# Score products on 64-column tiles, and the low parts of the first weight units at other steps and on other engines

### What does this kernel compute?

```python
for t in range(S):
    cur = einsum('bhd,bhe->bhde', u * k[t], v[t])
    y[:, :, t] = einsum('bhd,bhde->bhe', r[t], state + cur)
    state = w * state + einsum('bhd,bhe->bhde', k[t], v[t])
x = y as tokens x 384
h = x @ w_in;   x = maximum(h, 0)**2 @ w_out        # first network
h = x @ w_in2;  out = (h - tanh(h)) @ w_out2        # second network
```

### Which lines change?

- A score is cut into two halves of 64 key columns in place of four quads of 32: 16 matmuls, on array tiles of 64 rows by 64 columns. The halves take 64 or 128 query positions.
- `key_value` of tiles 0 to 3 is cut the same way, 8 matmuls in place of 16. Later tiles keep theirs.
- Unit 2 is split by GpSimd in two halves, as unit 0 was, with `lo1(0)` ahead of them and `lo1(1)` between; `first1(4)` waits for the first half alone, `first1(6)` for both.
- ScalarE makes the high parts of units 4 to 7 at steps 0, 2, 3 and 6 in place of 3, 4, 6 and 7, and does `hi1(0)` and `hi1(1)` ahead of units 2 and 3.
- VectorE makes the low part of unit 4 at step 3 ahead of `act1(6)` (before: step 4), and of unit 5 at step 4 (before: GpSimd, step 6). Unit 6 goes to GpSimd at step 6 (before: VectorE, step 7).
- Clearing the state is shared: ScalarE 1024 columns in place of 1536, GpSimd the other 512.

```diff
-        LO_POOL = [[0, 2, 5, 7], [1, 3, 5, 7]]
+        LO_POOL = [[0, 2, 6, 7], [1, 3, 5, 7]]
...
-        HI1_AT = {3: 4, 4: 5, 6: 6, 7: 7}
-
-        LO1_AT = {2: 3, 4: 4, 6: 5, 7: 6, 9: 7}
+        HI1_AT = {0: 4, 2: 5, 3: 6, 6: 7}
+
+        LO1_AT = {2: 3, 3: 4, 4: 5, 6: 6, 9: 7}
...
+            pool.memset(state_all[:, H * P:], 0.0).then_inc(s_const, 1)
...
-            def split_first():
-                hi, lo = unit_parts(0)
-                pool.wait_ge(*landed(0, 0))
-                pool.tensor_copy(hi, unit_raw(0, 0)).then_inc(s_whi0, 1)
-                pool.wait_ge(s_whi0, 1)
+            def split_lo_halves(n):
+                hi, lo = unit_parts(n)
                 cut = 2 * P
-                pool.tensor_tensor(lo[:, :, 0:cut], unit_raw(0, 0)[:, :, 0:cut], hi[:, :, 0:cut].bitcast(F32),
-                                   ALU.subtract).then_inc(s_lo0, 1)
-                pool.tensor_tensor(lo[:, :, cut:], unit_raw(0, 0)[:, :, cut:], hi[:, :, cut:].bitcast(F32),
+                if n == 0:
+                    pool.wait_ge(s_whi0, 1)
+                else:
+                    pool.wait_ge(s_whi, n)
+                pool.tensor_tensor(lo[:, :, 0:cut], unit_raw(0, n)[:, :, 0:cut], hi[:, :, 0:cut].bitcast(F32),
+                                   ALU.subtract).then_inc(s_lo_half, 1)
+                if n == 2:
+                    lo1(1)
+                pool.tensor_tensor(lo[:, :, cut:], unit_raw(0, n)[:, :, cut:], hi[:, :, cut:].bitcast(F32),
                                    ALU.subtract).then_inc(s_wlo_p, 1)
...
-            split_first()
+            pool.wait_ge(*landed(0, 0))
+            pool.tensor_copy(unit_parts(0)[0], unit_raw(0, 0)).then_inc(s_whi0, 1)
+            split_lo_halves(0)
...
-            split_lo(0, 2)
-            for m in range(LAG):
-                lo1(m)
-                if m == 1:
-                    products(TPB + 1)
+            lo1(0)
+            split_lo_halves(2)
+            products(TPB + 1)
+            lo1(2)
...
-            act.activation(state_all.rearrange("p (h t) -> p h t", t=P),
-                           ident.unsqueeze(1).to_broadcast([P, B * PAIRS * 2 * D // P, P]),
-                           ACT.Copy, scale=0.0).then_inc(s_stz, 1)
+            act.activation(state_all[:, 0:H * P].rearrange("p (h t) -> p h t", h=H),
+                           ident.unsqueeze(1).to_broadcast([P, H, P]), ACT.Copy, scale=0.0).then_inc(s_stz, 1)
+            hi1(0)
             split_hi(0, 2)
-            hi1(0)
+            hi1(1)
             split_hi(0, 3)
-            hi1(1)
             hi1(2)
...
-                    for quad in (3, 2, 1, 0):
-                        first = 32 * quad if a % 2 == 0 else 96 - 32 * quad
+                    for half in (1, 0):
+                        first = HP * half if a % 2 == 0 else HP - HP * half
                         for g in range(2):
                             rows, to = slice(HP * g, HP * g + HP), 512 * g + P * a
-                            mm = pe.matmul(dst[32 * quad:32 * quad + 32, to + first:to + P],
-                                           kT[rows, a, 32 * quad:32 * quad + 32], rT[rows, a, first:P],
+                            mm = pe.matmul(dst[HP * half:HP * half + HP, to + first:to + P],
+                                           kT[rows, a, HP * half:HP * half + HP], rT[rows, a, first:P],
                                            start=True, stop=True)
...
+                if T < TPB:
+                    for a in range(PAIRS):
+                        for g in range(2):
+                            mm = pe.matmul(kv_ps(T)[HP * g:HP * g + HP, D * a:D * a + D],
+                                           k_of(T)[:, P * a + HP * g:P * a + HP * g + HP],
+                                           v_of(T)[:, a, HP * g:HP * g + D], start=True, stop=True)
+                    mm.then_inc(s_kv, 1)
+                    return
...
-                if m < 2:
-                    pe.wait_ge(s_lo0, 1)
-                elif m == 2:
-                    pe.wait_ge(*lo_done(0, 0))
+                if m in (0, 4):
+                    pe.wait_ge(s_lo_half, m // Q + 1)
+                elif m in (2, 6):
+                    pe.wait_ge(*lo_done(0, 2 * (m // Q)))
...
+                    if m == 3:
+                        split_lo(0, LO1_AT[n])
                     if m + LAG < STEPS:
                         act1(m + LAG)
...
-                    if i == 0 and n in LO1_AT and LO1_AT[n] not in LO_POOL[0]:
+                    if i == 0 and n != 3 and n in LO1_AT and LO1_AT[n] not in LO_POOL[0]:
                         split_lo(0, LO1_AT[n])
```

More of the change, by code:

```diff
@@ L119, in build @@
             "s_w", "s_u", "s_const", "s_setup", "s_pow", "s_powT", "s_tab", "s_tr", "s_tile", "s_whi0", "s_zero")
-        s_stz, s_lo0 = sems("s_stz", "s_lo0")
+        s_stz, s_lo_half = sems("s_stz", "s_lo_half")
         s_tt = [sem(f"s_tt{i}") for i in range(2)]
@@ L908, in update_state @@
                     dve.wait_ge(s_stz, 1)
+                    dve.wait_ge(s_const, 7)
                 st = state[T % B]
```

### Where does the old version spend its time?

The page is one execution under the profiler, slowest core; times in us unless marked ns, Lnnn a source line. Parts: engine busy times, 40 slices in busy tenths (PEclk is TensorE's granted clock), DMA queues, the critical chain, the costliest instruction groups (busy, mean ns, idle before and its releaser), DMA issues.

```text
span 888.1 us, 17150 instructions
## 1 busy us (share of the span) xinstructions
PE 868.8 (98%) x6947; PEld 716.9 (81%) x6947; DVE 596.3 (67%) x812; ACT 453.7 (51%) x859; POOL 501.1 (56%) x376
## 2 busy tenths in 40 slices
PE   7889999999999999999999999999999999999998
PEld 6767888888888888888888788888888888888886
DVE  7778746555664574453456687787787787787775
ACT  7443232313223231321234687777777777777775
POOL 8656735444463454342247776666666666666664
PEclk9999999999999999999999999999999999999999
DMA  7622212211310211112032000000000000100000
GB/s 266 246 94 96 81 36 82 65 52 59 117 59 23 96 59 58 59 59 108 0 102 77 1 0 1 36 1 1 35 1 1 36 1 1 37 1 0 37 1 35
DMA packets 12174, 47.16 MB, mean 53 GB/s; under 512 B 1472, under 2 KB 2112, under 8 KB 12096
## 3 DMA queue, kind: packets, MB, share of 16 engines
q1 hardware_dynamic: 12096, 46.08, 14.6%
HBM read 41.36 MB, written 4.72 MB: 52 GB/s over the span
## 4 chain that ended last, share of the span: by engine, by line
PE 87%; POOL 4%; DMA 3%; DVE 2%; issue 2%; ACT 1%; SPq 0%; ACTq 0%; DVEq 0%; POOLq 0%
PE acc L644 14%; PE acc L646 13%; PE acc L645 13%; PE hid L644 10%; PE hid L646 10%; PE hid L645 10%; PE sc L646 3%; PE sc L644 3%; PE sc L645 3%; DMA x2T<-in_nat 2%; PE sc L678 2%; PE y L709 2%; PE y L693 2%; POOL wout_l L397 1%; DMA x2T<-in_win 1%
## 5 line engine op out<-in xcount | busy, mean ns | idle before, releaser
L391 POOL TENSOR_TENSOR g_l<-g_f,g_h 128x512 fp32r<-128x512 f32 x96 | 132.5, 1382 | 180.4 <-ACT g_h L488 180.4
L644 PE MATMUL acc<-g_h,wout_h 128*128 128x512 f32 x564 | 222.3, 394 | 2.1 <-POOL g_l L391 1.5
L645 PE MATMUL acc<-g_l,wout_h 128*128 128x512 f32 x564 | 219.8, 390 | 0.0
L646 PE MATMUL acc<-g_h,wout_l 128*128 128x512 f32 x564 | 219.6, 389 | 0.0
L488 ACT ACTIVATE g_h<-g_f 128x512 fp32r<-128x512 f32 x96 | 60.5, 630 | 280.6 <-DVE g_f L935 275.2
L402 POOL TENSOR_TENSOR area<-area 128x512 f32<-128x512 f32 x96 | 125.9, 1312 | 103.7 <-ACT area L506 103.7
L644 PE MATMUL hid<-x_h,win_h 128*128 128x512 f32 (+1 forms) x435 | 169.6, 390 | 3.6 <-DVE win_l L944 3.6
L645 PE MATMUL hid<-x_l,win_h 128*128 128x512 f32 (+1 forms) x435 | 169.1, 389 | 0.0
L646 PE MATMUL hid<-x_h,win_l 128*128 128x512 f32 (+1 forms) x435 | 169.0, 389 | 0.0
L407 POOL TENSOR_TENSOR g_l<-g_f,g_h 128x512 fp32r<-128x512 f32 x96 | 128.5, 1338 | 33.0 <-ACT g_h L521 33.0
L644 PEld LDWEIGHTS acc<-g_h,wout_h 128*128 128x128 f32 x564 | 105.8, 188 | 26.2 <-POOL g_l L407 1.4
(11 more groups left out here) (133 smaller groups left out, 1157.7 us busy)
## 6 DMA issues: line engine op xcount, KB each, us to landing
x2T<-in_nat SPq DMA_DIRECT2D x10, 736.0 KB, 5.8
area<-in_nat SPq DMA_DIRECT2D x10, 736.0 KB, 5.1
x2T<-in_tt SPq DMA_DIRECT2D x10, 512.0 KB, 3.9
area<-in_tt SPq DMA_DIRECT2D x10, 512.0 KB, 3.7
out<-x2T SPq DMA_DIRECT2D x18, 256.0 KB, 2.2
x2T<-in_win SPq DMA_DIRECT2D x4, 768.0 KB, 8.1
x2T<-in_wout SPq DMA_DIRECT2D x4, 768.0 KB, 6.5
area<-in_win SPq DMA_DIRECT2D x4, 768.0 KB, 4.4
```

The costliest lines, as they stand in the source:

```text
L391: pool.tensor_tensor(g_l[:, m % 4, :], g_f[:, m % 2, :], g_h[:, m % 4, :].bitcast(F32), ALU.subtract).then_inc(s_gl1, 1)
L644: pe.matmul(dst, wh, xh, start=first, stop=False)
L645: pe.matmul(dst, wh, xl, start=False, stop=False)
L646: return pe.matmul(dst, wl, xh, start=False, stop=last)
```

### How fast was the old version?

| | |
|---|---|
| median of 3 runs | 893.52 us (891.86 to 893.64) |
| profiled execution | 890.1 us, its span 888.1 us |
| TensorE busy (matmuls / weight loads) | 868.8 / 716.9 us, 6947 instructions each |
| VectorE, ScalarE, GpSimd busy | 596.3, 453.7, 501.1 us |
| DMA | 47.16 MB |
| chain that ended last | PE 87%, POOL 4%, DMA 3%, DVE 2%, issue 2% |

### Faster or slower?

The edit saved 1.3% of the run time.

| | before | after |
|---|---|---|
| median | 892.70 us (891.86 to 893.64, 4 runs) | 880.16 us (879.69 to 880.22, 4 runs) |
| profiled execution / its span | 890.1 / 888.1 us | 880.2 / 878.2 us |
| TensorE busy (matmuls / loads) | 868.8 / 716.9 us, 6947 each | 865.5 / 714.6 us, 6115 each |

After to before is 0.9867, 95% interval 0.9849 to 0.9884: 12.5 us between the medians, and 10.4 to 13.5 by the interval. The forecast was 884.0 (878 to 890). The profiled executions differ by 9.9 us, the forecast's sum was 9.5.

A forecast was written before the change was run, and what follows sets the result against it. TensorE, busy 868.8 of 888.1 us, bounds the kernel, with nearly all winnable time before 110 us or in its own work. Seven terms sum to -9.5: 890.1 to 880.6 profiled, 884.0 us on the median, range 878 to 890.

The forecast's parts named there:

- Term 1: Opening, scores and early k-v: fewer instructions remove most of 2.65 us of fetch stops, part staying near attend(3): -1.9 us.
- Term 2: GpSimd's g_l(0) ahead of unit 2: waits go, -2.0, but k-v(4) is late by 1.3: -0.7 us.
- Term 3: Wait before first1(8) at 62.41 us: unit 4's earlier copy and split remove it, -3.6 us.
- Term 4: Stretch 63.2 to 66.6 us, behind the long wait: granted clock returns from 0.50 to 1.00, -1.7 us.
- Term 5: VectorE from mask(5) on: added split of unit 5 makes k-v(5) wait, +1.2 us, ends 0 and 3.5.
- Term 6: k-v(6)'s mask wait goes because GpSimd alone splits unit 6 there: -1.6 us.
- Term 7: 20 scores in dense work: 64-column halves take 0.80 us each against 0.86, -1.2 us.
- Rival (d): Scores: every pass waits for its own load, 1.16 to 1.2 us a score; 892 us, chance 0.06.
- rival (e): Scores: four tiles' 64-column loads queue on one path, 1.7 us a score; some 905 us, chance 0.05.
- (b): All ends well: no fetch wait in the opening, k-v(4) and k-v(5) don't wait; 881 us, chance 0.10.
- (c): Waits return one step later: mask(6) late, k-v(5) waits 3 to 4 us, clock falls; 888 us, chance 0.14.

The follow-up runs named there:

- experiment 7: Changed kernel with the old 32-column quad scores for tiles 0 to 3 only, early k-v still by 64: 880.8 us, ratio 0.9868.
- experiment 1: Kernel before with only the 64-column scores and early k-v by 64 columns added: 888.15 us, ratio 0.9953.
- experiment 4: Changed kernel with the old quad scores for tiles 4 to 23 only: 883.03 us, ratio 0.9901.
- experiment 2: Changed kernel with the old 32-column scores and early k-v, leaving the new splits alone: 883.65 us, ratio 0.9906.
- experiment 6: Changed kernel with VectorE's split of unit 5's low part at step 5 instead of 4: 878.88 us, ratio 0.9848.
- experiment 10: Changed kernel with unit 5's low part a step later and mask(4) ahead of decay(5) on VectorE: 881.86 us, ratio 0.9874.
- experiment 8: Changed kernel with GpSimd's old order, both halves of unit 2 ahead of lo1(0) and lo1(1): 883.18 us, ratio 0.9897.
- experiment 3: Kernel before with only unit 4 moved, high part at step 0 and low part at step 3 ahead of act1(6): 886.69 us, ratio 0.9944.
- Experiment 9: Changed kernel with the splits of units 5 and 6 put back as before: 879.84 us, beside 880.31 us for the changed kernel.
- experiment 5: Kernel before with 28 warm-up matmuls of 32 columns in place of 7 of 128, 84 more instructions: 902.36 us, ratio 1.0106.
- 11: Changed kernel with unit 5's low part later, mask(4) ahead of decay(5), and decay(4) ahead of the state's first two updates: 881.28 us, ratio 0.9866.

### Why was the prediction right, and where it was off?

**Term 1 (fewer instructions, -1.9).** Right: attend(3) starts 1.76 earlier. The step "one boundary lands near the end of attend(3), where part of the wait remains" failed, since all 2.65 us of stops went; TensorE passes 449, 705 (in attend(3), at 21.79) and 961 records without one. By experiment 7 the early start is worth 0.6 to 1.7 at the end, and in experiment 1, without term 2, nothing of it is left by second1(0). Other idle time ahead took some of it: 0.98 before attend(1), where mask(1) was met at 0.65, and the transposes at 7.33 waited 0.87 for a DMA in place of 0.51. What the term left out are the later stops, 0.57 at record 3009 and 0.84 at 8385, which went too: 1.4 more. Whether fewer instructions took these two away, or only the other places of the boundaries, stays open: experiment 4, with the old scores there, has none either.

**Term 2 (g_l(0) ahead, -2.0 + 1.3 = -0.7).** The three waits shrank from 2.0 to 0.4, and a new one of 1.31 came: -0.3. The place was wrong. "Late next: k-v(4)" is score(5), behind decay(5) on VectorE, and ScalarE's copy of unit 4 has no part in it: it was over at 41.2 (39.76 + 1.47), and diagonal(5) started at 41.64, when bonus(5) let it. Experiments 2, 6 and 10 show the wait where the profile has it. That the 1.3 foreseen and the 1.31 measured agree is luck. That the order is worth more than its waits was missed: undone, it costs 3.0 (experiment 8); in the profile 1.7 of it is the clock behind the longer wait, in one unprofiled execution it is not.

**Term 3 (-3.6)** is shown by experiment 3, and the wait is gone in the changed kernel.

**Term 4 (the clock, -1.7)** was right on the profiled execution and mis-sized for the median. The profiled execution of before ran at a mean clock of 0.998, that is, one low stretch. The 20 executions of before beside experiments 1 to 4 lie from 0.992 to 1.000, and their time goes with it: 888.6 to 889.8 at 1.000, 890.1 to 891.0 at 0.998, 893.3 to 896.3 at 0.994 or less. The two in the middle ran at 0.996 and took 892.1 and 892.2, and 0.2% of 888 us is 1.8 us more than in the profile. The changed kernel ran at 0.999 or 1.000 in all its eight executions. "The sum is made on it and then moved up by that" was the failing step: most of what lay between profile and median was not a constant but more of term 4. Where the low stretches of the other executions stand no profile shows; but experiment 1, which keeps the wait of 3.6, still ran at 0.992 to 1.000, experiment 3, without it, at 0.996 to 1.000, and experiment 2 at 0.998 to 1.000. The account of the miss: 893.5 less the 9.5 of the sum is 884.0. Of the 3.8 down to 880.16, 0.8 is that the median of before came out as 892.7, 0.4 the sum itself (9.9), and 2.6 that the changed kernel's median lies at its profiled time, where before's lies 2.6 above it, some 2 of it by the clock.

**Term 5 (+1.2)** measured 1.31 at k-v(5), with mask(6) behind VectorE's split of unit 5 as worked out; experiment 6 takes it away. The two sides of the difference were both early in the working (60.7 and 59.9; mask(6) ended at 62.39 and TensorE came at 61.14), and most of that cancels.

**Term 6 (-1.6)**: k-v(6) went from 1.60 to 0.26, and 0.49 came at k-v(7): -0.85. The 0.49 is not this term's: experiments 1 (0.50) and 9 (0.53) have it with unit 6 where it was before. Experiment 9 gives 1.0 for k-v(6) alone.

**Term 7 (20 x -0.06)**: a score measured 0.83, not 0.80, and the whole block lost 0.075 to 0.08, so 1.5 in place of 1.2. The 0.03 is more than the sum allowed for loads and change of shape, and the other half came from a row that nobody costed, the attend part's 0.94 to 0.90. With all parts as measured (1.76 + 1.4 + 0.3 + 3.6 + 1.7 - 1.3 + 0.9 + 1.5) the sum is 9.9. That the forecast's sum is within 0.4 of it is in part luck: 1.4 of later stops left out on one side, 0.4 and 0.7 too much in terms 2 and 6 on the other. Rival (d) needed 1.16 us a score and rival (e) 1.7; 0.83 excludes both. On the loads the Trainium skill ("TensorE: Matmul & The Clock Gate", section "The mechanism" of its Part 3) lets a load overlap a running matmul only when the row group differs; read, as in the prediction, as every pass paying for its own load, that gives a score of 1.1 to 1.2, and the 0.83 measured on 64*64 tiles goes against it.

**The rivals.** The time lies nearer to (b), 881, than to the forecast, but not by its reasons: k-v(5) waited. (c) did not happen in the changed kernel, but it is a near thing: in experiment 4 k-v(5) waits 2.13 and the clock falls, which is that rival. Its 888 does not follow from "+2.3 and 0": with item 4 at 0 and item 5 at 2.3 the time is 886.8, and 888 needs item 5 at its upper end of 3.5.

**What would show it.** No idle over 2 us after 30 us, clock 1.00 from 5 us on, second1(0) without a wait, 48 packets: as said. attend(3) came at 21.00, not 20.3, for the two idle times named under term 1; first1(8), one group of nine products (2.04) ahead of score(6) at 58.57, started at 56.5, not 55.

### What carries over to other kernels?

Before a sum made on one profile is moved to the median, look at why the executions differ: here the mean granted clock of each run gave it away, and a change that shortens the waits is worth that spread too. Undo the parts one by one, since a move that looked like part of the gain (units 5 and 6) can be worth nothing, and one step's shift of it 1.3 us. Here a mask moved ahead of a decay on a full engine only handed its wait to the next reader.

### What did the runs show of the hardware?

- **Stops between instruction packets.** Where TensorE's records are short (an old score is 128 of them, loads and matmuls, in 0.87 us) it stopped for 0.1 to 1.9 us, at records 449, 705 and 961 among others, each 193 more than a multiple of 256; 20 such stops stand in five profiles (before, experiments 2, 3, 5 and 7). An instruction packet had begun to move 2.2 to 2.7 us before TensorE went on. Most boundaries pass without a stop: the kernel before has six stops in 54 packets. The changed kernel, with half the instructions in a score, has none. Between network products alone, 0.228 us apart, there is none in either kernel.
- **The clock can fall behind one wait.** With waits of 3.62 (experiment 1), 3.56 (before), 3.18 (5), 2.93 (3), 2.38 (8), 2.13 (4) and 1.82 us (11) goes a stretch of 3.4 us at half the clock, worth 1.5 to 1.7 us each. With one of 2.96 us in experiment 5, one of 2.38 in experiment 1 and one of 1.83 in experiment 10 the profile shows none. So the same wait can cost 2 us in one execution and 4 in another.
- **VectorE and GpSimd stretch each other.** decay(5), 2.32 us beside GpSimd's subtractions, took 1.70 in experiment 10, where it ran 1.6 us later, and VectorE's 128x1536 split took 1.75, 2.11 and 2.57 in the changed kernel's profile. GpSimd's 128x512 subtraction took 1.28 at 44.90 and 1.99 on average beside decay(5) (3.97 for two).
